# A fused mixer kernel: batch 1's attention moved ahead of the first spatial product, and batches run two stages apart

**Profile.** The page is one execution under the profiler, slowest core; times in us unless marked ns, Lnnn a source line. Parts: engine busy times, 40 slices in busy tenths (PEclk is TensorE's granted clock), DMA queues, the critical chain, the costliest instruction groups (busy, mean ns, idle before and its releaser), DMA issues.

```text
span 509.3 us, 6433 instructions
## 1 busy us (share of the span) xinstructions
PE 464.0 (91%) x2486; PEld 413.0 (81%) x2486; DVE 234.7 (46%) x489; ACT 197.9 (39%) x410; POOL 104.4 (21%) x89
## 2 busy tenths in 40 slices
PE   4917767899999999999999999999999999999997
PEld 4706456798799799898799799898799799889996
DVE  2592553846532355746532355746533255642100
ACT  4554354535531343435531334435531334542111
POOL 3265335423000002422000012422000011540000
PEclk9958586999999999999999999999999999999999
DMA  7734230100000400100000400100000000000000
GB/s 208 221 114 135 84 89 1 44 1 0 17 0 2 103 1 1 58 1 0 16 2 1 102 1 1 58 1 1 17 0 1 14 1 0 16 1 15 2 14 14
DMA packets 16355, 17.33 MB, mean 34 GB/s; under 512 B 9727, under 2 KB 13763, under 8 KB 16325
## 3 DMA queue, kind: packets, MB, share of 16 engines
q1 hardware_dynamic: 16325, 16.93, 11.5%
HBM read 14.70 MB, written 2.23 MB: 33 GB/s over the span
## 4 chain that ended last, share of the span: by engine, by line
PE 84%; DVE 6%; ACT 5%; POOL 2%; issue 1%; DMA 1%; SPq 0%; ACTq 0%
PE spatial L845 42%; PE hidden L845 21%; PE front L845 20%; POOL v_lo L278 1%; DMA stream<-qT 1%; DVE stream L669 1%; DVE stream L700 1%; ACT vn L439 1%; DVE early L679 1%; DVE stream L737 1%; ACT u_hi L407 0%; DVE stream L704 0%; DVE early L659 0%; ACT h_hi L417 0%; ACT v_hi L454 0%
## 5 line engine op out<-in xcount | busy, mean ns | idle before, releaser
L845 PE MATMUL spatial<-w_hi,v_hi 128*128 128x352 f32 (+1 forms) x384 | 133.4, 347 | 3.7 <-POOL v_lo L278 3.6
L845 PE MATMUL spatial<-w_hi,v_lo 128*128 128x352 f32 (+1 forms) x384 | 125.6, 327 | 0.0
L845 PE MATMUL spatial<-w_lo,v_hi 128*128 128x352 f32 (+1 forms) x384 | 125.4, 327 | 0.0
L845 PEld LDWEIGHTS spatial<-w_hi,v_hi 128*128 128x128 f32 x384 | 72.1, 188 | 12.0 <-POOL v_lo L278 5.2
L845 PEld LDWEIGHTS spatial<-w_lo,v_hi 128*128 128x128 f32 x384 | 72.3, 188 | 3.0
L845 PEld LDWEIGHTS spatial<-w_hi,v_lo 128*128 128x128 f32 x384 | 72.1, 188 | 0.0
L765 DVE TENSOR_TENSOR late<-spatial,late 128x352 f32<-128x352 f32 (+1 forms) x48 | 25.3, 534 | 73.3 <-ACT late L463 64.3
L258 POOL TENSOR_TENSOR u_lo<-stream,u_hi 128x352 fp32r<-128x352 f32 (+1 forms) x12 | 11.7, 977 | 219.2 <-ACT u_hi L407 219.2
L278 POOL TENSOR_TENSOR v_lo<-vn,v_hi 128x512 fp32r<-128x512 f32 x32 | 41.1, 1284 | 60.6 <-ACT v_hi L454 60.6
L463 ACT ACTIVATE late<-hidden 128x352 f32<-128x352 f32 (+1 forms) x48 | 22.7, 472 | 68.7 <-PE hidden L845 68.4
L744 DVE BATCH_NORM_STATS2 bst<-vn 128x6 f32<-128x512 f32 x36 | 24.9, 693 | 33.7 <-ACT vn L439 33.7
(11 more groups left out here) (160 smaller groups left out, 855.6 us busy)
## 6 DMA issues: line engine op xcount, KB each, us to landing
late<-wT SPq DMA_DIRECT2D x8, 544.0 KB, 3.5
early<-kT SPq DMA_DIRECT2D x4, 544.0 KB, 3.9
stream<-qT SPq DMA_DIRECT2D x4, 544.0 KB, 3.7
v_sb<-vN SPq DMA_DIRECT2D x8, 256.0 KB, 4.4
out<-late SPq DMA_DIRECT2D x8, 176.0 KB, 1.8
ds_sb<-dft_s SPq DMA_DIRECT2D x1, 1164.5 KB
out<-late SPq DMA_DIRECT2D x4, 192.0 KB, 1.9
late<-wT SPq DMA_DIRECT2D x2, 272.0 KB, 3.8
```

What stands on the lines that cost most here:

```text
L845: return nc.tensor.matmul(out, lhsT, rhs, start=start, stop=stop)
```

**Timings so far.**

| what | value |
|---|---|
| median of three runs | 512.6 us (508.31 to 514.98) |
| the profiled execution: its time, its span | 511.37 us, 509.3 us |
| PE busy, share of the span | 464.0 us, 91% |
| PE idle from 0 to 100 us | 33.5 us (sum over ten windows) |
| PE idle from 100 us to the end | 11.8 us |
| DVE, ACT, POOL busy | 234.7, 197.9, 104.4 us |

**Computes.**

```python
# batch 4, heads 4, seq 1088, head_dim 32, d_model 128
q_p, k_p = phi(q), phi(k)                  # 8 x 8 products of two projections, 64 features a head
num = q_p @ (k_p^T v);  den = q_p @ sum_s(k_p) + 1e-6
x = num / den                              # linear attention, heads side by side: [b, 1088, 128]
u = x + real(fft(fft(x, axis=1), axis=2))  # the DFT stage
un = (u - mean(u)) / sqrt(var(u) + 1e-6)   # over the 128 channels
x2 = u + relu(un @ w_ch1) @ w_ch2          # the MLP, 128 -> 512 -> 128
h = relu(x2 @ w_in); gu, v = h[..., :512], h[..., 512:]
v_n = (v - mean(v)) / sqrt(var(v) + 1e-6)
v_s = einsum('ts,bsd->btd', w_spatial, v_n) + b_spatial[None, :, None]   # 1088 x 1088 times 1088 x 512
out = (gu * v_s) @ w_out
```

**Modification.** Batch 1's keys, queries, numerator and denominator, and DFT are put into a new `start()`, between the pieces of batch 0's front. It ends with batch 1's `residual`. A body then runs the spatial product of batch s, beside its v stage and first chunk the MLP of batch s+1, and beside chunks 1 and 2 the attention and DFT of batch s+2. There are four bodies. Batch 1's front gets its own scratch, laid over `v_lo` and `v_hi`, which are empty until then; `stream` and the x2 parts become double, and the raw W rows are staged in the second x2 pair. The spatial chunks 1 and 2 use two PSUM banks in place of four, and v uses one bank (another for tile 1) in place of two. POOL begins on W only when batch 0's fold is done, and splits each W tile in three instructions.

```diff
-        stream = sb("stream", [P, S])
+        streams = [sb(f"stream{i}", [P, S]) for i in range(2)]
+        early_main = sb("early", [P, 3360])
+        early_next = sb("early_next", [P, 3360], over="v_lo")
+        w_nd_next = sb("w_nd_next", [P, 2, P], over="v_lo", at=4 * 3360)
-        x2 = [sb(f"x2_{x}", [P, NT * P], F32R) for x in ("hi", "lo")]
+        x2s = [[sb(f"x2_{x}{i}", [P, NT * P], F32R) for x in ("hi", "lo")] for i in range(2)]
+        stage = [sb(f"stage{i}", [P, S], over=f"x2_{x}1") for i, x in enumerate(("hi", "lo"))]
+        q_next = [sb(f"q_next{i}", [P, 2, CW], F32R, over="v_hi", at=8 * CW * i) for i in range(2)]
         def v_bank(n):
-            return SP[0] if n == 1 else XP[n % 2]
+            return SP[2] if n == 1 else XP[0]
+        def s_bank(c, d):
+            return SP[d % 2 if c else d]
...
         # POOL
-                    pool.tensor_tensor(w_lo[:, n, :], stage[:, n % 2, :], w_hi[:, n, :].bitcast(F32),
-                                       ALU.subtract).then_inc(w_rest, 1)
+                    for t0, tn in CHUNKS:
+                        last = pool.tensor_tensor(w_lo[:, n, t0:t0 + tn], stage[n % 2][:, t0:t0 + tn],
+                                                  w_hi[:, n, t0:t0 + tn].bitcast(F32), ALU.subtract)
+                    last.then_inc(w_rest, 1)
...
-            for n in range(NT - 2):
-                w_rest_of(n)
+            pool.wait_ge(folded, 1)
+            w_rest_of(0)
+            w_rest_of(1)
+            w_rest_of(2)
             u_rest(0, 0)
             u_rest(0, 1)
-            w_rest_of(NT - 2)
+            w_rest_of(3)
+            w_rest_of(4)
             u_rest(0, 2)
-            pool.wait_ge(u_split, NC)
+            x2_rest(0, 0)
+            w_rest_of(5)
+            w_rest_of(6)
+            x2_rest(0, 1)
+            w_rest_of(7)
+            x2_rest(0, 2)
...
         # DVE, the end of start()
+                cos_sin(1, 0)
+                v_stats(0, 0)
+                cos_sin(1, 1)
+                residual(1)
+                v_norm(0, 0)
+                v_stats(0, 1)
...
         # PE, start() from batch 0's last numden on (cut), and the body
+                numden(0, 2)
+                keys(1)
+                dft_over_d(0)
+                kv(1)
+                dft_over_s(0, 0)
+                query(1, 0, 0)
+                dft_over_s(0, 1)
+                query(1, 0, 1)
+                center_u(0, 0)
+                query(1, 1, 0)
...
+                up(0, 2, 3)
+                dft_over_d(1)
+                down(0, 2, 2)
+                down(0, 2, 3)
+                dft_over_s(1, 0)
+                v_half(0, 0)
+                dft_over_s(1, 1)
+                v_half(0, 1)
+            def body(s):
+                f, g = s + 1, s + 2
+                mlp, front, after = f < B, g < B, f < B
+                for n in range(NT - 1):
+                    if n + 2 < NT:
+                        v_half(s, n + 2)
...
+                    if mlp and n >= 3:
+                        c, half = divmod(n - 3, 2)
+                        up(f, c, 2 * half)
+                        up(f, c, 2 * half + 1)
+                    for j, d in enumerate(order):
+                        mix(0, d, n, n + 1)
...
+                        if mlp and n >= 3 and j == 2:
+                            down(f, c, 2 * half)
+                    if mlp and n >= 3:
+                        down(f, c, 2 * half + 1)
...
+                mix(1, 1, 0, 3)
+                if front:
+                    query(g, 1, 0)
+                mix(1, 1, 3, 6)
+                if front:
+                    numden(g, 0)
+                    query(g, 1, 1)
+                mix(1, 1, 6)
+                gate_u(s, 1, 1)
...
-            body(0, False, True)
-            for b in range(1, B):
-                body(b, True, True)
-            body(B, True, False)
+            start()
+            for s in range(B):
+                body(s)
```

More of the change, by code:

```diff
@@ L3 @@
 from contextlib import ExitStack
+import math
 F32 = mybir.dt.float32
@@ L220, in _ @@
                     load_v(b + 2)
-                store(b, 2)
-                if b + 2 < B:
                     load_q(b + 2)
+                for c in range(NC):
+                    store(b, c)
             sp.wait_ge(stored, 16 * B * NC)
@@ L298, in _, with round_w, round_b @@
             for b in range(B):
[L299 to L303, removed]
                 for n in range(NT):
                     v_rest(b, n)
+                    if b + 1 < B:
+                        if n == 1:
+                            u_rest(b + 1, 0)
+                        if n == 4:
+                            u_rest(b + 1, 1)
+                        if n == 6:
+                            u_rest(b + 1, 2)
+                            x2_rest(b + 1, 0)
+                        if n == 8:
+                            x2_rest(b + 1, 1)
+                            x2_rest(b + 1, 2)
         @block.scalar
         def _(act):
[L309 to L322, removed]
+            def round_w(n):
+                act.wait_ge(ld_w[n % 2], 16 * (n // 2 + (2 if n == NT - 1 else 1)))
+                if n < NT - 1:
+                    act.activation(w_hi[:, n, :], stage[n % 2][:], ACT.Copy).then_inc(w_rounded, 1)
+                else:
+                    act.wait_ge(setup, 9)
+                    act.activation(w_tb[0:TAIL, :], stage[n % 2][0:TAIL, :], ACT.Copy)
+                    act.activation(w_ta[:], stage[n % 2][:], ACT.Copy).then_inc(w_rounded, 1)
+            def round_b():
                 act.wait_ge(ld_b, 32)
@@ new lines, in start @@
+            def start():
+                q_round(0, 0)
+                keys(0)
+                q_round(0, 1)
+                query(0, 0, 0)
+                query(0, 0, 1)
+                act.wait_ge(ld_raw, 32)
+                act.activation(wi_sb[0][:], wi_raw, ACT.Copy).then_inc(raw_rounded, 1)
+                act.activation(w2_sb[0][:], w2_raw, ACT.Copy).then_inc(raw_rounded, 1)
+                query(0, 1, 0)
+                query(0, 1, 1)
+                q_round(0, 2)
+                numden_copy(0, 0)
+                act.wait_ge(w1_proj, 1)
+                act.activation(w1_sb[0][:], SP[0][:, :], ACT.Copy).then_inc(w1_rounded, 1)
+                query(0, 2, 0)
+                query(0, 2, 1)
+                numden_copy(0, 1)
+                numden_copy(0, 2)
+                keys(1)
+                q_round(1, 0)
+                round_w(0)
+                q_round(1, 1)
+                dft_copies(0)
+                round_w(1)
+                sines_copy(0, 0)
+                query(1, 0, 0)
+                sines_copy(0, 1)
+                query(1, 0, 1)
+                round_w(2)
+                u_round(0, 0)
+                square(0, 0)
+                square(0, 1)
+                numden_copy(1, 0)
+                deviation(0, 0)
+                square(0, 2)
+                query(1, 1, 0)
+                deviation(0, 1)
+                hidden(0, 0, 0)
+                hidden(0, 0, 1)
+                deviation(0, 2)
+                query(1, 1, 1)
+                q_round(1, 2)
+                hidden(0, 0, 2)
+                hidden(0, 0, 3)
+                u_round(0, 1)
+                numden_copy(1, 1)
+                round_w(3)
+                query(1, 2, 0)
+                hidden(0, 1, 0)
+                hidden(0, 1, 1)
+                query(1, 2, 1)
+                round_w(4)
+                hidden(0, 1, 2)
+                hidden(0, 1, 3)
+                u_round(0, 2)
+                numden_copy(1, 2)
+                x2_round(0, 0)
+                round_w(5)
+                hidden(0, 2, 0)
+                hidden(0, 2, 1)
+                round_w(6)
+                hidden(0, 2, 2)
+                hidden(0, 2, 3)
+                x2_round(0, 1)
+                dft_copies(1)
+                round_w(7)
+                x2_round(0, 2)
+                sines_copy(1, 0)
+                v_relu_of(0, 0)
+                sines_copy(1, 1)
+                v_std_of(0, 0)
+                v_relu_of(0, 1)
+                round_w(8)
+                round_b()
@@ new lines, in body @@
+            def body(s):
+                f, g = s + 1, s + 2
+                mlp, front, after = f < B, g < B, f < B
+                for n in range(NT):
+                    v_round_of(s, n)
+                    if n == 1 and s:
+                        out_copy(s - 1, 2)
+                    if n + 1 < NT:
+                        v_std_of(s, n + 1)
+                    if n + 2 < NT:
+                        v_relu_of(s, n + 2)
+                    if not mlp:
+                        continue
+                    if n < NC:
+                        square(f, n)
+                        deviation(f, n)
+                    if n == 1:
+                        u_round(f, 0)
+                    if n >= 3:
+                        c, half = divmod(n - 3, 2)
```

(324 more changed lines are left out.)

696 lines of the change are left out of this document (253 added, 443 removed).

**Forecast.** Latency was taken to bound the kernel until about 94.6 us, TensorE after it. 512.6 less 27 us of moved TensorE work plus 15 us of longer opening gave 500.6 us; predicted 500.5 us, range 490 to 510.

**Effect.** New time over old: 1.038, so slower.

| | median | runs |
|---|---|---|
| kernel before | 511.15 us | 508.31 to 514.98 |
| changed kernel | 530.98 us | 530.14 to 531.04 |

The ratio is 1.038, with a 95% interval from 1.029 to 1.047: slower by 3.8%, some 19.8 us.

A forecast was written before the change was run, and what follows sets the result against it.

The forecast's parts named there:

- The opening: Ahead of the first spatial product: it grows, with that product starting near 110 us, 15 us later than before.
- the divide of x and the fold that prepares the DFT: In the opening on DVE: without POOL's W work beside them, steps of 2.55 and 2.92 us save 4 to 5 us together.
- the fuller TensorE: In the opening: TensorE, given more work in its gaps, should hold its clock; no size in us given.
- The 39 us of batch 0's work: In the opening after batch 0's fold: TensorE work left at full clock, about 39 us, with 27 us more added in order.
- The size of what moved: One batch's attention and DFT, moved off the saturated stage into the opening: some 27 us of TensorE at full clock.
- The term for the queries: Within the moved TensorE work: 24 query matmuls at about 0.33 us, 8 us.
- The bodies: Full stage: stays about as dense, the MLP between v tiles hiding the v chain; fewer PSUM banks cost a little.
- The opposite outcome that was named: Opening of 122 us or more plus few-us stalls per body gives 514 us; chance within 2% 0.37, slower beyond 0.06.

**Why the prediction was wrong.**

The prediction was 500.6 us, as 512.6 less 27 us of saturated TensorE work plus 15 us of a longer opening. The kernel took 530.98 us. The main cause is that the bodies did not stay dense: in the in-order queues of ACT and POOL, the v tile that TensorE needed next stood behind MLP work that waited for TensorE. With only that order mended, the kernel took 509.7 us.

**The opening (all ahead of the first spatial product): right in kind, 3 us short.** The prediction had that product start near 110 us; it starts at 112.9 us, 18.3 us later than before. It also said that the divide of x and the fold that prepares the DFT, both on DVE, save 4 to 5 us together without POOL's W work beside them. The first DFT matmul starts at 33.85 us against 38.57 us, 4.7 us earlier, and the steps of 2.55 and 2.92 us are now 0.53 and 0.65 us. And the fuller TensorE was to hold its clock there: its mean over the opening went from 0.80 to 0.89. (The 39 us of batch 0's work that the prediction put at full clock match the 39.5 us that TensorE was busy from 40 us to the first spatial product, and there its clock was at 0.59 to 0.93 up to 90 us; no term of the sum hangs on it.)

The sum had no term for the end of the opening: there PE waits 7.8 us for the first v rest, while ACT and POOL finish W's last tile and bias row one after the other. How much of it could be saved stays open. With the rounding of that tile and row moved forward on ACT, the kernel took 529.51 against 530.68 us and the first spatial product started at 113.05 us, because the moved steps held up batch 1's residual, the DVE additions that end its DFT: it ended at 110.2 us, against 105.7 without the move.

**The size of what moved: near, with one term too high.** It was put at 27 us on TensorE at full clock. With the stalls of the bodies taken away by order alone, TensorE's busy time behind the opening is 380.8 us against 403.0, 22.2 us less. Its first 5 us there are at a granted clock of 0.50, half the full one, which hides some 2.5 us more (an estimate). That makes about 25. The term for the queries was too high: 24 matmuls at 0.33 us, 8 us. The rows that it was read from show no query matmul, and 0.33 us is the length of one from start to end, of which half overlaps the next. In the kernel before they start 0.16 us apart, so that 24 of them hold TensorE for some 4 us (an estimate):

```profile
134.52 0.32 PE L845 MATMUL spatial<-h_hi,wq_hi 128*128 128x352 f32 x1
134.68 0.32 PE L845 MATMUL spatial<-h_hi,wq_lo 128*128 128x352 f32 x1
```

**The bodies (the spatial products, with other batches' work beside them): this step failed.** "The bodies stay about as dense as now: the MLP between v tiles hides the v chain." The MLP is long enough to hide it, but it also stands in the same queues. A v tile is a row tile of the spatial product's input, which ACT rounds (`v_hi`) and POOL splits (`v_lo`, the v rest). In each v tile's turn ACT did its MLP steps before it rounded the next v tile, and the last of those steps wait for MLP matmuls that TensorE does at the end of the tile. So TensorE came to the next tile, and its v rest was then still to be rounded by ACT and split by POOL: 0.6 and 1.3 us behind the last MLP step, behind 1.1 us of DVE where a chunk ends. POOL's own order did the same once more with the u rests (the low parts of the MLP's u). The waits for v rests rose from 3.6 to 29.6 us; leaving out the one that ends the opening, from 1.6 to 21.8. Idle time behind the opening rose from 11.8 to 26.3 us. This is the main cause of the measured outcome: with v tiles put ahead of MLP steps on ACT and POOL, and not one instruction, buffer or bank changed, the kernel took 509.7 us instead of 530.7, with 8.2 us of such waits left, 7.8 of them at the end of the opening. ACT's order alone gave 12.8 us of it (517.9 us). The Trainium skill, in PSUM — Partial Sum Buffer, Engine vs sequencer instructions, states that the queues of ScalarE, VectorE and GpSimdE are strict FIFO; the trace agrees, `v_hi` of one tile starting at 140.19 us behind `x_hi`, an MLP step, at 139.75, though its input had been ready since 134.2 us.

**A cost on top that was not in the sum: the clock.** In the kernel before, the granted clock behind the opening was 1.00. In the changed kernel it was 0.98: 0.50 (1.2 GHz) in a few stretches, and 1.00 (2.4 GHz) in the rest. TensorE waited nine times for 1.55 to 2.61 us behind the opening, and behind five of these waits the clock fell, but behind the others it did not. Of the rows here (windows of the changed kernel, columns as above), the first follows the wait of 7.8 us at the end of the opening, and the second a wait of 2.01 us that ended at 262.81; the stretch from 156 to 158 us, behind a wait of 2.60 us that ended at 155.35, has 1.00:

```profile
113.00:116.00 3.00, 3.00 (x10) 3.00 (x11) 0.00 (x0) 0.00 (x0) 0.00 (x0) 0.50 0.00 0
264.00:266.00 2.00, 2.00 (x8) 2.00 (x8) 1.93 (x6) 0.18 (x1) 1.06 (x1) 0.50 0.00 0
```

With the order mended, the same 2113 matmul records were 8.2 us shorter, and some 2.5 us are still in them, in the 5 us at 0.50 behind the opening: about 11 us in all (the granted clocks of the changed kernel, read in windows of 5 us, give 10.2). So some of the waits of 2 us cost more than their 2 us.

**The account.** About 25 us came off the work behind the opening. Idle time took back 14.5 and the clock about 11, so that the bodies came out 0.6 us longer, and the 18.3 us of the opening stood unpaid. 18.3 + 0.6 is the 18.9 us between the spans.

**The opposite outcome that was named,** an opening of 122 us or more and stalls from two-bank chunks, did not come: the opening ends at 112.9 us, and no row shows a wait for those banks. Its 514 us were also too low for what it named. The longer opening by itself gives 512.6 - 27 + 27.4 = 513.0 us, which leaves 1 us for stalls of a few us in each body. The measured 530.98 us lie above it because of stalls with another cause.

**What stays open.** Even with the order mended the change gives no clear gain: 0.998 (0.996 to 1.001). The bodies then save 20.6 us (414.7 to 394.1), the opening costs 19.1 (113.7 against 94.6), 4 us more than the 15 of the sum. An order that takes W's last steps off the end of the opening and does not hold up batch 1's residual was not run. The residual ended at 105.7 us in the changed kernel, and where it held the start, that came 2.9 us behind it, so the start could come near 109 us if W is ready by then (an estimate). Nor was scratch of its own for batch 1 tried, in place of that over the v tiles. POOL's work on each W tile in three instructions in place of one was not tested alone either: on the eight full tiles it took 24.8 us against 20.4, and what that cost or saved the kernel is not shown.

**What to carry to other kernels.**

When independent work is put beside a latency chain to hide it, go through every in-order queue that both share and put the piece that the bottleneck engine needs first in the next step ahead of all that depends on the bottleneck engine's last work of this step. A sum of busy times doesn't show this: ACT was busy for 36% of the span and DVE for 44%. And when a step is moved forward in an in-order queue, look at what it now stands in front of: W's last steps, moved forward on ACT, put the end of batch 1's residual off from 105.7 to 110.2 us, and the time stayed within 1.2 us.

**What the runs showed of the hardware.**

- Where TensorE had waited 2 to 2.6 us for a v rest, its granted clock fell at times right behind the wait: it was 0.83 and 0.84 in two stretches of 10 us, thus 1.2 GHz for a part of them, with spatial matmuls on `v_lo` of up to 525 ns against a median of 323. It did not fall behind each: behind a wait of 2.60 us that ended at 155.35 us it stayed at 1.00. With those waits nearly gone, the clock was 1.00 from 5 us behind the opening on, and the same matmuls took 8.2 us less in sum.
- DVE additions with both inputs in SBUF took 2.22 and 3.00 us a pair beside POOL work, and 0.79 us without it, in the same place of the program. Here POOL subtracted tensors that lie in SBUF. The Trainium skill, in SBUF — State Buffer, section SBUF: two separate sides, tells of a port pair that these two engines share: a DVE instruction with two SBUF inputs and a POOL instruction that reads SBUF block each other, and whichever starts first holds the pair for its whole instruction; the trace agrees, both here and in the divide and fold steps that fell from 2.55 and 2.92 us to 0.53 and 0.65 us once POOL waited.
